# Softmax sums applied to the attention output, and the low parts of the probabilities moved to VectorE, in a fused attention and two-MLP kernel

## The chip, the cores and the metric

The kernel runs on one core of a Trainium2 chip. The metric is the device time of one execution in microseconds (us). The engines are named as in the profile: PE (TensorE, matmuls), PEld (its weight loads), DVE (VectorE), ACT (ScalarE), POOL (GpSimd) and SP (SyncE, which here only issues DMAs).

## What is computed

Attention over pooled keys, then two MLPs, each on the output of the one before. There are 2 batches of 12288 tokens with 128 channels; the keys are 768 per batch, and they serve as values too. Both hidden layers have 2048 units.

```python
kv_pool = kv.reshape(B, H // r, r, W // r, r, C).mean(axis=(2, 4))     # r = 4
k = v = kv_pool.reshape(B, -1, C) @ w_sr
s = (q @ k.transpose(0, 2, 1)) / np.sqrt(C)
s = s - s.max(-1, keepdims=True)
a = np.exp(s)
a /= a.sum(-1, keepdims=True) + 1e-09
x = (a @ v).reshape(B * S, C)
h = x @ w_in;   y1 = (h / (1 + np.exp(-1.702 * h))) @ w_out
h = np.maximum(y1 @ w_in2, 0);   y2 = (h * h) @ w_out2
```

## The kernel before

The 24576 tokens are worked on in 48 tiles of 512. Every matmul is done with split operands: a value is cast to a shorter type (its high part, `_hi`), the cast is subtracted from the value (its low part, `_lo`), and three matmuls (high by high, low by high, high by low) add up in PSUM (`three_passes`, L259 to L262). So each tensor that enters a matmul has a cast and a subtraction in its way, and the question is everywhere which engine does these two.

A tile's matmuls are 32 hidden chunks, two to a pair, 8 pairs for each MLP. For a pair PE computes the hidden values (`up`) into one of two PSUM banks; ACT reads them (`gelu`, or `rectify` and `square`) into `act_full`; DVE casts (`act_hi`, L623) and subtracts (`act_lo`, L625); PE multiplies by the second weight (`down`) three pairs later (`LAG`). `up` may be two pairs ahead of ACT, and ACT two pairs ahead of DVE.

The program is a software pipeline. Each iteration `t` has a `first_half` (8 pairs of MLP 1 for tile t+1) and a `second_half` (8 pairs of MLP 2 for tile t), and in between stands the attention of two later tiles. In the second half the scores of tile t+3 are computed in four blocks of 128 tokens, all in one PSUM bank (`s_bank`): `score`, the row maximum on DVE (`row_max`, L603), `exp` on ACT with the row's sum, the sum's reciprocal on DVE (`invert`, L608 and L611), the product of probabilities and reciprocal on POOL (`normalise`, L730), and a transpose in blocks of 32 on DVE (`turn`, L617). ACT must load another function table to change from gelu to exp and back. Then SP issues 16 DMAs (`move_turned`, L209) that carry `turned` into `pt_lo`, keys on the partitions. In the next iteration ACT casts that to `pt_hi` (`split_pt_hi`, L458, six of 128x512, behind gelu 4 to 6) and POOL subtracts (`split_pt_lo`, L744); PE multiplies with the values (`value`, six steps, from pair 7 of the first half to pair 1 of the second), and ACT copies the result x out of PSUM (`copy_x`), casts it (`split_x_hi`), and POOL subtracts (`split_x_lo`). `q` goes the same way by `split_q_hi` and `split_q_lo`.

All engines work in the order in which their instructions are written; a wait on a semaphore holds everything behind it on that engine. Semaphores count: `act_split` the pairs that DVE has split, `h_done` and `h_read` the hidden banks filled and read, and so on.

Iterations 1 to 12 do one thing more: they fetch the second batch's keys in 12 chunks. SP issues the load late in the iteration's queue (behind `store_y`), and DVE pools the chunk (`pool`, L587) behind pair 2 of the same first half. Iteration 21 projects them (`project_unit`). Ahead of iteration 0 lies a prologue: pooling and projection for batch 1, the attention of tiles 0 to 2, the splitting of the weights in 16 chunks on POOL (`split_w`), and a first half numbered -1.

## Time and profile before

| | |
|---|---|
| median of 3 runs | 2836.07 us (2835.95 to 2836.46) |
| profiled execution, its own time | 2833.78 us, span 2832.0 us |
| PE busy | 2594.9 us (92%), 11268 matmuls |
| DVE busy | 2309.3 us (82%) |
| ACT busy | 1742.4 us (62%) |
| POOL busy | 953.5 us (34%) |
| waits: DVE `pool` for its chunk | 93.8 us in 12 waits |
| waits: ACT gelu for DVE `act_lo` | 280.3 us in 170 waits |

A share of busy time is an average over the whole span. Matmuls overlap in the records: one of 128x512 is listed with 0.39 us, but the next one starts after 0.23, so the distance between starts, and not the busy time, says what PE needs. What ends an idle time stands in square brackets behind the instruction that follows it.

### The profile page before, as it was taken

The page shows a single profiled execution, that of the slowest core. Times are in us where ns is not written, and L with a number is a line of the kernel's source. Part 1 is how long each engine was busy: PE and PEld are TensorE (multiplying, and loading weights), DVE is VectorE, ACT ScalarE, POOL GpSimd, SP SyncE. Part 2 cuts the span into 40 slices and gives each one's busy share as a digit, 9 for nine tenths or more (in the row PEclk, how much of TensorE's full clock was granted, in tenths as well). Part 3 has the DMA queues.
Part 4 walks back from the last instruction along what each step waited for, and adds up shares of the span by engine and source line. Part 5 has one row for each costly group of instructions (what it writes and reads, how often), then busy time and mean ns, then how long its engine had stood idle before and what let it go on. Part 6 is the DMA issues. An engine that isn't in the chain of part 4 may idle for free.

```text
span 2832.0 us, 35948 instructions
## 1 busy us (share of the span) xinstructions
PE 2594.9 (92%) x11268; PEld 2119.0 (75%) x11268; DVE 2309.3 (82%) x2388; ACT 1742.4 (62%) x2168; POOL 953.5 (34%) x612
## 2 busy tenths in 40 slices
PE   4688888887888999999999999999999999999999
PEld 3477777776777777777787777777777777877787
DVE  5477778777877888888888888888888888888886
ACT  2255566655556666666666566666666666666676
POOL 4633222222322334324333433333343324333320
PEclk8899999999999999999999999999999999999999
DMA  4211111121111121111111111211111121112000
GB/s 161 75 38 37 37 37 37 44 58 46 37 37 37 30 59 30 30 40 49 30 30 50 39 30 30 59 30 30 41 48 30 30 53 36 30 33 56 26 27 12
DMA packets 179501, 117.92 MB, mean 42 GB/s; under 512 B 14480, under 2 KB 162064, under 8 KB 179472
## 3 DMA queue, kind: packets, MB, share of 16 engines
q1 hardware_dynamic: 178320, 114.09, 14.8%
q10 hardware_dynamic: 1152, 3.47, 0.3%
q8 instruction: 15, 0.25, 0.0%
q14 instruction: 14, 0.11, 0.0%
HBM read 29.43 MB, written 12.58 MB: 15 GB/s over the span
## 4 chain that ended last, share of the span: by engine, by line
PE 28%; DVE 25%; issue 18%; SPq 15%; ACT 8%; DMA 5%; POOL 1%; DVEq 0%; ACTq 0%
SPq L209 15%; DVE act_hi L623 13%; DVE act_lo L625 4%; PE h_bank L260 4%; PE h_bank L262 4%; PE h_bank L261 4%; DVE neg_max L603 3%; PE yx_bank L260 3%; DVE turned L617 3%; PE yx_bank L262 3%; PE yx_bank L261 3%; DMA pt_lo<-turned 2%; ACT act_full L485 2%; DMA kv_late<-kv_t 2%; PE y_bank L260 2%
## 5 line engine op out<-in xcount | busy, mean ns | idle before, releaser
L625 DVE TENSOR_TENSOR act_lo<-act_full,act_hi 128x1024 fp32r<-128x1024 f32 x768 | 1093.0, 1423 | 26.5
L623 DVE CAST act_hi<-act_full 128x1024 fp32r<-128x1024 f32 x768 | 807.5, 1051 | 236.9 <-ACT act_full L485 149.0
L474 ACT ACTIVATE act_full<-h_bank 128x1024 f32<-128x1024 f32 x384 | 393.5, 1025 | 410.9 <-DVE act_lo L625 280.3
L260 PE MATMUL h_bank<-in_hi,w_hi 128*128 128x512 f32 x1536 | 607.4, 395 | 14.1 <-issue 8.2
L730 POOL TENSOR_TENSOR probs<-probs,inv_sum 128x768 f32<-128x768 f32 x192 | 303.2, 1580 | 930.4 <-DVE inv_sum L611 930.3
L261 PE MATMUL h_bank<-in_hi,w_lo 128*128 128x512 f32 x1536 | 605.5, 394 | 0.0
L262 PE MATMUL h_bank<-in_lo,w_hi 128*128 128x512 f32 x1536 | 604.7, 394 | 0.0
L744 POOL TENSOR_TENSOR pt_lo<-pt_lo,pt_hi 128x512 fp32r<-128x512 f32 x288 | 486.1, 1719 | 349.1 <-ACT pt_hi L458 349.1
L480 ACT ACTIVATE relu<-h_bank 128x1024 f32<-128x1024 f32 x384 | 391.8, 1020 | 59.8 <-PE h_bank L262 56.5
L485 ACT ACTIVATE act_full<-relu 128x1024 f32<-128x1024 f32 x384 | 407.8, 1062 | 21.3 <-DVE act_lo L625 11.7
L260 PE MATMUL y_bank<-act_hi,w_hi 128*128 128x512 f32 x768 | 308.5, 402 | 87.4 <-DVE act_lo L625 83.6
L260 PEld LDWEIGHTS h_bank<-in_hi,w_hi 128*128 128x128 f32 x1536 | 292.2, 190 | 74.6 <-issue 15.7
L262 PEld LDWEIGHTS h_bank<-in_lo,w_hi 128*128 128x128 f32 x1536 | 292.0, 190 | 63.4
L260 PE MATMUL yx_bank<-act_hi,w_hi 128*128 128x512 f32 x768 | 308.4, 402 | 27.2 <-DVE act_lo L625 22.3
L261 PEld LDWEIGHTS h_bank<-in_hi,w_lo 128*128 128x128 f32 x1536 | 292.5, 190 | 54.5
L262 PE MATMUL y_bank<-act_lo,w_hi 128*128 128x512 f32 x768 | 306.4, 399 | 0.0
L261 PE MATMUL y_bank<-act_hi,w_lo 128*128 128x512 f32 x768 | 305.9, 398 | 0.0
L262 PE MATMUL yx_bank<-act_lo,w_hi 128*128 128x512 f32 x768 | 300.2, 391 | 0.0
L261 PE MATMUL yx_bank<-act_hi,w_lo 128*128 128x512 f32 x768 | 300.1, 391 | 0.0
L451 ACT ACTIVATE probs<-s_bank,neg_max 128x768 f32<-128x768 f32 x184 | 166.2, 903 | 190.4 <-DVE neg_max L603 189.9
L260 PEld LDWEIGHTS y_bank<-act_hi,w_hi 128*128 128x128 f32 x768 | 148.0, 193 | 124.5 <-DVE act_lo L625 88.6
L451 ACT ACT_TABLE_LOAD x45 | 57.7, 1283 | 261.7 <-DVE neg_max L603 261.7
(82 smaller groups left out, 2963.5 us busy)
## 6 DMA issues: line engine op xcount, KB each, us to landing
pt_lo<-turned SPq DMA_DIRECT2D x768, 96.0 KB, 2.2
y_t<-y_out SPq DMA_DIRECT2D x48, 256.0 KB, 3.1
q_raw<-q_t SPq DMA_DIRECT2D x47, 256.0 KB, 3.0
kv_late<-kv_t SPq DMA_DIRECT2D x12, 512.0 KB, 5.0
relu<-w_all SPq DMA_DIRECT2D x8, 256.0 KB, 7.8
probs<-kv_t SPq DMA_DIRECT2D x2, 512.0 KB, 10.4
turned<-kv_t ACTq DMA_DIRECT2D x2, 512.0 KB, 15.0
w_raw<-w_all SPq DMA_DIRECT2D x4, 256.0 KB, 5.3
```

The source lines that it names most:

```text
L209: sp.dma_start(dst, src[:, :, g, :]).then_inc(turned_in, 16)
L260: nc.tensor.matmul(out, w_parts[0], m_parts[0], start=start, stop=False)
L261: nc.tensor.matmul(out, w_parts[1], m_parts[0], start=False, stop=False)
L262: return nc.tensor.matmul(out, w_parts[0], m_parts[1], start=False, stop=stop)
L451: nc.scalar.activation(probs[:, j, :].rearrange("p (h k) -> p h k", h=2), view, ACT.Exp, bias=neg_max[:, j:j + 1], accum_out=row_sum[:, j: ...
L474: nc.scalar.activation(act_full[:, p % 2, :], h_bank[p % 2][:, :], ACT.Gelu_apprx_sigmoid)\
L480: nc.scalar.activation(relu[:, p % 2, :], h_bank[p % 2][:, :], ACT.Relu).then_inc(h_read, 1)
L485: nc.scalar.activation(act_full[:, p % 2, :], relu[:, p % 2, :], ACT.Square)\
L623: nc.vector.tensor_copy(act_hi[p % 4][:, :], act_full[:, p % 2, :]).then_inc(act_hi_done, 1)
L625: nc.vector.tensor_tensor(act_lo[p % 4][:, :], act_full[:, p % 2, :], act_hi[p % 4][:, :].bitcast(F32), ALU.subtract).then_inc(act_split, 1)
L730: nc.gpsimd.tensor_tensor(probs[:, j, :], probs[:, j, :], inv_sum[:, j:j + 1].to_broadcast([128, KEYS]), ALU.mult)\
L744: nc.gpsimd.tensor_tensor(pt_lo[:, c, :], pt_lo[:, c, :].bitcast(F32), pt_hi[:, c, :].bitcast(F32), ALU.subtract).then_inc(pt_lo_done, 1)
```

## The change

- `normalise` is gone. `turn` transposes the bare exponentials as soon as `exp` is done. The four reciprocals of a tile are made at once (`invert(a)`, at the start of the next first half), written by SP to a row in DRAM (`spread_inv`: 512 numbers, 4 bytes apart from their neighbours on the partition side) and read back onto all partitions (`fetch_inv`). In the place of ACT's `copy_x`, DVE's `scale_x` multiplies x by them on its way out of PSUM.
- `split_pt_lo` goes from POOL to DVE, in three instructions of 128x1024 behind pairs 4, 5 and 6; ACT's `split_pt_hi` is three instructions too, behind gelu 5, 6 and 7. The first `value` step comes one half pair later, the last at the start of pair 2.
- `row_max` of the first score block moves ahead of the splitting of pair 7.
- The chunks of the second batch are fetched one iteration ahead of their pooling.
- `split_q_hi` moves from the next first half into the second half; `y1_hi` goes behind gelu 0; some waits are written in another order.
- Prologue: another order of banks, of weight splitting on POOL and of loads on SP; ACT issues 8 of the 16 moves of tile 0.
- `ACT_HI` is empty: its branch (`act_hi_too`, `act_hi_act_done`) issues nothing, and DVE casts all pairs, as before.

```diff
+ACT_HI = ()
...
-probs_done = sem("probs_done")
+inv_out = sem("inv_out")
+inv_in = sem("inv_in")
...
+    body(1, 0, 0, load=True)
+    with eng.Fori(2, 1 + KV_CHUNKS) as t:
+        body(t, 0, 0, load=True, chunk=True)
+    body(1 + KV_CHUNKS, 0, 0, chunk=True)
...
-    def move_turned(a):
+    def spread_inv(a):
+
+        sp.wait_ge(inv_sum_done, a + 1)
+        positive(sp, inv_in, 16 * a)
+        sp.dma_start(inv_row[0, :].rearrange("(s p) -> p s", p=128), inv_sum[:, :],
+                     allow_slow_non_contiguous=True).then_inc(inv_out, 16)
+
+    def fetch_inv(a):
+        sp.wait_ge(inv_out, 16 * (a + 1))
+        positive(sp, x_copied, a)
+        sp.dma_start(inv_b[:, :], inv_row[0, :].partition_broadcast(128)).then_inc(inv_in, 16)
+
+    def move_turned(a, groups=range(GROUPS)):
+        spread_inv(a)
         sp.wait_ge(turned_done, SUB * a + SUB)
         positive(sp, x_done, a)
...
+        for i in groups:
+            move(sp, i)
+        fetch_inv(a)
...
-    move_turned(0)
+    move_turned(0, (0, 1))
     load_q(2)
-    load_w(8)
-    load_w(9)
+    for n in range(8, 14):
+        load_w(n)
...
     move_turned(1)
-    load_q(3)
-    for n in range(10, W_CHUNKS):
-        load_w(n)
...
+    move_turned(2)
...
+        if scores is not None and not last_scores:
             load_q(t + 4)
         if not (isinstance(t, int) and t == 0):
             store_y(t - 1)
-        if chunk:
+        if load:
             sp.wait_ge(pooled_done, KV_CHUNKS - 1 + t)
             load_kv(1, t - 1, KV_CHUNKS, kv_late[:, :])
...
+        if scores is not None:
+            move_turned(t + 3)
...
-        pe.wait_ge(pt_lo_done, KC * a + c + 1)
+        if c % 2 == 0:
+            pe.wait_ge(pt_lo_done, KC // 2 * a + c // 2 + 1)
...
     def early_values(p, e):
-        if 4 <= p <= 6 and e < 2:
-            value(1, 2 * (p - 4) + e, 0)
+        if p in (5, 6):
+            value(1, 3 * (p - 5) + e, 0)
...
-            if values is not None and p == PAIRS - 1 and e != 1:
-                value(t + 2, e // 2, values)
+            if values is not None and (p, e) == (PAIRS - 1, 2):
+                value(t + 2, 0, values)
 
         def between_second(p, e):
-            if values is not None and p <= 1 and e != 1:
-                value(t + 2, 2 + 2 * p + e // 2, values)
             if scores is not None and (p, e) in ((0, 0), (1, 1), (3, 0), (5, 0)):
                 j = {0: 0, 1: 1, 3: 2, 5: 3}[p]
                 score(t + 3, j, score_view(s_bank), SUB * (t + 3) + j)
+            if values is not None and e != 1 and 1 <= 2 * p + e // 2 + 1 <= 5:
+                value(t + 2, 2 * p + e // 2 + 1, values)
...
     def exp(a, j, view):
+        positive(act, turned_done, SUB * (a - 1) + j + 1)
+        if j == 0:
+            positive(act, guard_done, a)
         act.wait_ge(neg_max_done, SUB * a + j + 1)
-        positive(act, turned_done, SUB * (a - 1) + j + 1)
...
-    def copy_x(a):
-        act.wait_ge(x_done, a + 1)
-        positive(act, x_lo_done, a)
-        nc.scalar.activation(x_full[:, :], yx_bank[:, :], ACT.Copy).then_inc(x_copied, 1)
...
     def gelu(p, n):
+        positive(act, act_split, n - 1)
         act.wait_ge(h_done, n + 1)
-        positive(act, act_split, n - 1)
...
-        if not alone and not first:
-            y1_hi(t, first_pair(t - 1, PAIRS - 1), second_pair(t - 1, PAIRS - 1), in_hi[1][:, :])
...
+                if p == 4:
+                    split_pt_hi(1, 0)
+                    split_pt_hi(1, 2)
+                if p == 5:
+                    split_pt_hi(1, 4)
+                if p == 2:
+                    split_q_hi(3)
...
+            if first and p == 2:
+                y1_hi(0, PAIRS - 1, PAIRS - 1, in_hi[1][:, :])
+            elif not first and p == 0:
+                y1_hi(t, first_pair(t - 1, PAIRS - 1), second_pair(t - 1, PAIRS - 1), in_hi[1][:, :])
+            elif not first and p == 2:
+                copy_y2(t - 1)
+            if values is not None and p == 5:
+                split_pt_hi(t + 2, 0)
...
+            if values is not None and p >= 6:
+                split_pt_hi(t + 2, 2 * (p - 5))
         if alone:
-            copy_x(1)
             split_x_hi(1, 0, 0)
...
-            if p == 2 and values is not None:
+            if p == 1 and values is not None:
                 split_x_hi(t + 2, first_pair(t, PAIRS), 0)
+            if p == 4 and scores is not None and not last_scores:
+                split_q_hi(t + 4)
...
-    for c in range(KC):
+        if a == 0:
+            act.wait_ge(turned_done, SUB)
+            move(act, 2)
+            move(act, 3)
+    for c in range(0, KC, 2):
         split_pt_hi(0, c)
...
+        if j == 2:
+            split_x_hi(0, 0, 1)
...
-    def invert(a, j):
+    def invert(a):
+        dve.wait_ge(exp_done, SUB * a + SUB)
+        nc.vector.tensor_scalar(guarded[:, :], row_sum[:, :], EPS, None, ALU.add).then_inc(guard_done, 1)
+        dve.wait_ge(guard_done, a + 1)
+        positive(dve, inv_out, 16 * a)
+        nc.vector.reciprocal(inv_sum[:, :], guarded[:, :]).then_inc(inv_sum_done, 1)
...
-    def turn(a, j):
-        dve.wait_ge(probs_done, SUB * a + j + 1)
         if j == 0:
             positive(dve, turned_in, MOVES * a)
         nc.vector.transpose(turned[:, :, j, :],
                             probs[:, j, :].rearrange("p (b u) -> p b u", u=32)).then_inc(turned_done, 1)
...
+    def split_pt_lo(a, c):
+        dve.wait_ge(pt_hi_done, KC // 2 * a + c // 2 + 1)
+        nc.vector.tensor_tensor(pt_lo[:, c:c + 2, :], pt_lo[:, c:c + 2, :].bitcast(F32),
+                                pt_hi[:, c:c + 2, :].bitcast(F32), ALU.subtract).then_inc(pt_lo_done, 1)
+
+    def scale_x(a):
+        dve.wait_ge(x_done, a + 1)
+        dve.wait_ge(inv_in, 16 * (a + 1))
+        positive(dve, x_lo_done, a)
+        natural = [part.rearrange("c (i s u) -> c i s u", s=SUB, u=32) for part in (x_full[:, :], yx_bank[:, :])]
+        nc.vector.tensor_tensor(natural[0], natural[1],
+                                inv_b[:, :].rearrange("c (s i u) -> c i s u", s=SUB, u=32),
+                                ALU.mult).then_inc(x_copied, 1)
...
-    def first_half(t, chunk=False, project=False):
+    def first_half(t, values, scores, chunk=False, project=False):
         alone = isinstance(t, int) and t < 0
         first = isinstance(t, int) and t == 0
+        if not alone and values is not None and not first:
+            invert(t + 2)
         for p in range(PAIRS):
+            if p == PAIRS - 1 and not alone:
+                if scores is not None:
+                    row_max(t + 3, 0, score_view(s_bank))
             split_gelu(t, p)
...
+            if alone:
+                if p == 4:
+                    split_pt_lo(1, 0)
+                    split_pt_lo(1, 2)
+                if p == 5:
+                    split_pt_lo(1, 4)
+                    turn(2, 0)
+                if p == 6:
+                    turn(2, 1)
+                    scale_x(1)
...
             if chunk and p == 2:
-                pool(KV_CHUNKS, kv_late[:, :], t, t - 1)
...
+                pool(KV_CHUNKS, kv_late[:, :], t - 1, t - 2)
+            if values is not None and p >= 4 and p < 7:
+                split_pt_lo(t + 2, 2 * (p - 4))
+        if alone:
+            turn(2, 2)
+            turn(2, 3)
+            invert(2)
...
-        if scores is None:
...
-        row_max(a, 0, view)
-        invert(a, 0)
-        split_square(t, 0)
-        row_max(a, 1, view)
-        turn(a, 0)
-        invert(a, 1)
-        split_square(t, 1)
-        row_max(a, 2, view)
-        split_square(t, 2)
-        turn(a, 1)
-        invert(a, 2)
-        split_square(t, 3)
-        split_square(t, 4)
-        row_max(a, 3, view)
-        turn(a, 2)
-        split_square(t, 5)
-        invert(a, 3)
-        split_square(t, 6)
-        turn(a, 3)
-        split_square(t, 7)
+        for p in range(PAIRS):
+            if p == 1:
+                if scores is not None:
+                    row_max(a, 1, view)
+                    turn(a, 0)
+                if values is not None:
+                    scale_x(t + 2)
+                if scores is not None:
+                    turn(a, 1)
+            if p == 2 and scores is not None:
+                row_max(a, 2, view)
+            if p == 3 and scores is not None:
+                turn(a, 2)
+            if p == 5 and scores is not None:
+                row_max(a, 3, view)
+            if p == 6 and scores is not None:
+                turn(a, 3)
+            split_square(t, p)
...
     for j in range(SUB):
         row_max(0, j, early_scores[j % 3])
         if j >= 1:
-            invert(0, j - 1)
-        if j >= 2:
...
+            turn(0, j - 1)
     turn(0, SUB - 1)
-    for j in range(1, SUB):
+    invert(0)
+    for j in range(SUB):
         row_max(1, j, early_scores[(SUB + j) % 3])
...
+    invert(1)
+    for j in range(3):
         row_max(2, j, early_scores[(2 * SUB + j) % 3])
...
+    for c in range(0, KC, 2):
+        split_pt_lo(0, c)
+    turn(1, 0)
+    turn(1, 1)
+    scale_x(0)
+    turn(1, 2)
+    turn(1, 3)
+    row_max(2, 3, early_scores[(2 * SUB + 3) % 3])
...
-    def normalise(a, j):
-        pool.wait_ge(inv_sum_done, SUB * a + j + 1)
-        nc.gpsimd.tensor_tensor(probs[:, j, :], probs[:, j, :],
-                                inv_sum[:, j:j + 1].to_broadcast([128, KEYS]), ALU.mult)\
-            .then_inc(probs_done, 1)
...
-    def split_pt_lo(a, c):
-        pool.wait_ge(pt_hi_done, KC * a + c + 1)
-        nc.gpsimd.tensor_tensor(pt_lo[:, c, :], pt_lo[:, c, :].bitcast(F32),
-                                pt_hi[:, c, :].bitcast(F32), ALU.subtract).then_inc(pt_lo_done, 1)
...
     split_q_lo(0)
-    for j in range(SUB):
-        normalise(0, j)
+    split_w(0)
+    split_w(1)
     split_q_lo(1)
...
-    def iteration(t, values, scores, chunk=False, project=False):
-        if scores is not None and not (isinstance(t, int) and t == 0):
-            split_q_lo(t + 3)
+
+    def iteration(t, values, scores, load=False, chunk=False, project=False, last_scores=False):
         if values is not None:
-            for c in range(KC):
-                split_pt_lo(t + 2, c)
-        for j in range(SUB):
-            if scores is not None:
-                normalise(t + 3, j)
-            if j == 1 and values is not None:
-                split_x_lo(t + 2, 0)
+            split_x_lo(t + 2, 0)
+        if scores is not None and not last_scores:
+            split_q_lo(t + 4)
```

## Rows read from the trace of the kernel before

**Rows 1.** The page: busy time of each engine, and the clock of TensorE in 40 slices

```profile
PE 2594.9 (92%) x11268; PEld 2119.0 (75%) x11268; DVE 2309.3 (82%) x2388; ACT 1742.4 (62%) x2168; POOL 953.5 (34%) x612
...
PEclk8899999999999999999999999999999999999999
```

**Rows 2.** Windows view, one tile of the steady part: us, busy per engine, PEclk, DMA

```profile
1288.00:1343.50 55.50, 53.10 (x235) 43.23 (x235) 48.00 (x49) 36.20 (x45) 19.49 (x13) 1.00 0.14 38
```

**Rows 3.** Timeline of PE, one steady tile: start us, us, what, [idle before <-its releaser]

```profile
1719.65 0.39 PE L260 MATMUL y_bank<-act_hi,w_hi 128*128 128x512 f32 x1
...
1728.27 0.40 PE L262 MATMUL y_bank<-act_lo,w_hi 128*128 128x512 f32 x1
...
1739.67 0.39 PE L262 MATMUL y_bank<-act_lo,w_hi 128*128 128x512 f32 x1
1741.80 0.44 PE L260 MATMUL s_bank<-k_hi,q_hi 128*128 128x384 f32 x1 [1.74 <-ACT probs L451]
...
1767.28 0.39 PE L262 MATMUL h_bank<-in_lo,w_hi 128*128 128x512 f32 x1
1768.21 0.50 PE L260 MATMUL yx_bank<-act_hi,w_hi 128*128 128x512 f32 x1 [0.55 <-DVE act_lo L625]
```

**Rows 4.** Timeline of DVE, the same tile

```profile
1722.58 0.69 DVE L623 CAST act_hi<-act_full 128x1024 fp32r<-128x1024 f32 x1
...
1727.60 1.74 DVE L623 CAST act_hi<-act_full 128x1024 fp32r<-128x1024 f32 x1 [1.22 <-ACT act_full L474]
1729.38 2.21 DVE L625 TENSOR_TENSOR act_lo<-act_full,act_hi 128x1024 fp32r<-128x1024 f32 x1
...
1738.40 0.95 DVE L603 TENSOR_REDUCE neg_max<-s_bank 128x1 f32<-128x768 f32 x1
...
1769.65 1.23 DVE L625 TENSOR_TENSOR act_lo<-act_full,act_hi 128x1024 fp32r<-128x1024 f32 x1
```

**Rows 5.** Timeline of POOL, the same tile

```profile
1726.22 10.46 POOL L744 TENSOR_TENSOR pt_lo<-pt_lo,pt_hi 128x512 fp32r<-128x512 f32 x6 [5.37 <-ACT pt_hi L458]
```

**Rows 6.** Timeline of ACT, the same tile

```profile
1725.51 1.15 ACT L458 ACTIVATE pt_hi<-pt_lo 128x512 fp32r<-128x512 f32 x2 [1.73 <-DMA pt_lo<-turned]
...
1739.46 1.28 ACT L451 ACT_TABLE_LOAD   x1 [6.76 <-DVE neg_max L603]
```

**Rows 7.** Timeline of SP's queue, the next tile (SPq: the issuing of DMAs)

```profile
1769.07 10.35 SPq L209 DMA_DIRECT2D pt_lo<-turned  x16
```

**Rows 8.** Instructions grouped by line and shape: busy us, mean ns, idle before

```profile
L744 POOL TENSOR_TENSOR pt_lo<-pt_lo,pt_hi 128x512 fp32r<-128x512 f32 x288 | 486.1, 1719 | 349.1 <-ACT pt_hi L458 349.1
...
L730 POOL TENSOR_TENSOR probs<-probs,inv_sum 128x768 f32<-128x768 f32 x192 | 303.2, 1580 | 930.4 <-DVE inv_sum L611 930.3
```

**Rows 9.** Waits from 202 to 945 us: total us, times, longest

```profile
DVE pooled L587 <- DMA kv_late<-kv_t: 93.8, 12, 8.3
...
PE y_bank L260 <- DVE act_lo L625: 83.6, 12, 7.5
```

**Rows 10.** Timelines of DVE and of SP's queue in one tile of that stretch

```profile
454.53 1.22 DVE L587 TENSOR_REDUCE pooled<-kv_late 128x1024 f32 x1 [7.64 <-DMA kv_late<-kv_t]
...
449.59 0.34 SPq L186 DMA_DIRECT2D kv_late<-kv_t  x1
```

**Rows 11.** Timeline of DVE: the low part of y1 in iterations 1 and 45

```profile
192.50 0.68 DVE L637 TENSOR_TENSOR in_lo<-y_bank,in_hi 128x512 fp32r<-128x512 f32 x1
...
2716.26 0.68 DVE L637 TENSOR_TENSOR in_lo<-y_bank,in_hi 128x512 fp32r<-128x512 f32 x1
```

**Rows 12.** Timelines of PE and of SP's queue in the prologue

```profile
61.20 0.69 PE L260 MATMUL h_bank<-k_hi,q_hi 128*128 128x384 f32 x1 [12.75 <-POOL q_lo L725]
...
75.73 0.76 PE L260 MATMUL h_bank<-in_hi,w_hi 128*128 128x512 f32 x1 [4.61 <-issue]
...
123.57 0.76 PE L260 MATMUL h_bank<-in_hi,w_hi 128*128 128x512 f32 x1 [3.59 <-issue]
...
45.71 10.45 SPq L209 DMA_DIRECT2D pt_lo<-turned  x16
```

More of the change, by code:

```diff
@@ L623, in split @@
                 nc.vector.tensor_copy(act_hi[p % 4][:, :], act_full[:, p % 2, :]).then_inc(act_hi_done, 1)
-                dve.wait_ge(act_hi_done, n + 1)
-                nc.vector.tensor_tensor(act_lo[p % 4][:, :], act_full[:, p % 2, :],
-                                        act_hi[p % 4][:, :].bitcast(F32), ALU.subtract).then_inc(act_split, 1)
+                dve.wait_ge(act_hi_done, halves + 1)
+                low(p, n)
             def split_gelu(t, p):
                 n = first_pair(t, p)
-                split(p, n, h_read, n + 1)
+                if p in ACT_HI and not (isinstance(t, int) and t < 0):
+                    dve.wait_ge(act_hi_act_done, len(ACT_HI) * t + ACT_HI.index(p) + 1)
+                    low(p, n)
+                else:
+                    own = sum(f not in ACT_HI for f in range(p))
+                    halves = p if isinstance(t, int) and t < 0 else (2 * PAIRS - len(ACT_HI)) * t + PAIRS + own
+                    split(p, n, halves, h_read, n + 1)
             def split_square(t, p):
-                split(p, second_pair(t, p), square_done, PAIRS * t + p + 1)
+                halves = (2 * PAIRS - len(ACT_HI)) * t + (2 * PAIRS - len(ACT_HI)) + p
+                if isinstance(t, int) and t == TILES - 1:
+                    halves -= PAIRS - len(ACT_HI)
+                split(p, second_pair(t, p), halves, square_done, PAIRS * t + p + 1)
             def y1_lo(t, hi, lo):
@@ new lines, in second_half @@
+                for p in range(PAIRS):
[9 more added lines that the diff above has]
+                        row_max(a, 2, view)
+                    if p == 3 and scores is not None:
+                        turn(a, 2)
[4 more added lines that the diff above has]
+                    split_square(t, p)
+                    if p == 4 and isinstance(t, int) and t == TILES - 2:
+                        y1_lo(TILES - 1, in_hi[0][:, :], in_lo[0][:, :])
```

176 lines of the change are left out of this document (62 added, 114 removed).

## The prediction

> **What bounds the kernel now.** I read the page first. PE is busy 92% and DVE 82%, and TensorE's clock is granted in full in all slices but two at the start [rows 1], so the steady tiles are limited by order and not by the clock. Next the windows of one steady tile: it takes 55.50 us, with DVE busy for 48.0 of them and POOL for 19.5 [rows 2]. Listed busy time overstates PE, so I went to its timeline: 39 matmuls of 512 columns start from 1719.65 to 1728.27, 38 steps of 0.227 us [rows 3]. A tile has 192 such for the MLPs, 18 for the values and 24 of 384 columns for the scores: 210 x 0.227 + 24 x 0.170 = 51.8 us. So PE stands idle for 3.7 us of each tile. Two places hold most of it [rows 3]: score block 1 starts 2.13 us after the matmul before it, 1.90 lost, and waits for exp of block 0, since all blocks share one bank; a `down` at 1768.21 loses 0.70 waiting for DVE. The remaining 1.1 is many short restarts.
>
> Why is exp 0 late? Its row maximum starts at 1738.40 [rows 4], behind the splitting of pair 7, and ACT's table load begins only when it is there, at 1739.46 [rows 6]. And DVE is late because of POOL: beside POOL's six `pt_lo` from 1726.22 to 1736.68 [rows 5] a cast takes 1.74 us and a subtraction 2.21, where the same instructions take 0.69 and 1.23 with POOL idle [rows 4].
>
> A second kind of tile stands in iterations 1 to 12. DVE waits there 93.8 us in 12 waits for `kv_late`, and PE 83.6 us for DVE [rows 9]: the load is issued at 449.59 and DVE's pooling starts at 454.53 after 7.64 us idle [rows 10]. The marks of y1's low part (L637, one a tile) measure both kinds: from 192.50 to 2716.26 [rows 11] are 44 iterations, 2523.8 us, 57.4 on average. The third part is the prologue: PE starts the first MLP at 75.73 and iteration 0 at 123.57 [rows 12], 48 us for a half tile whose 96 matmuls need 22.
>
> **The change, part by part.** *POOL's work.* `normalise` (192 x 1.58 us) and `pt_lo` (288 x 1.72) leave POOL [rows 8]: 4 x 1.58 + 6 x 1.72 = 16.6 of its 19.5 us a tile. Only one q and one x subtraction are left, both in the second half. DVE's collisions go with it. Its new sum is 16 pairs x (0.69 + 1.23) = 30.7, three `pt_lo` of the act_lo shape 3 x 1.23 = 3.7, eight row maxima and turns at 0.95 = 7.6 [rows 4], y1 and `scale_x` at 0.68 [rows 11] = 1.4, the reciprocals 0.3, and two collisions left, (1.74 - 0.69) x 2 = 2.1: 45.8 us against 48.0, in spite of 5 us of added work. That is under PE's 51.8, so DVE is no bound by its sum; what counts is whether its order holds PE up.
>
> *The first half, in order.* The moves start now when turn 3 ends, 1769.07, and take 10.35 us to issue [rows 7]. In the new order turn 3 stands ahead of pairs 6 and 7. The last `act_lo` of the half, which now ends at 1770.8 [rows 4], comes about 0.9 (the turn) and 1.1 (a collision) earlier, at 1768.8, and `invert` ends at 1769.1: where the moves start today. But now `spread_inv` is issued ahead of them. No row shows a DMA of 512 single numbers. Its issue is bounded by 0.34 us, that of a 128-piece load [rows 10], and by 1.7: a move has 32 x 6 pieces of 512 bytes and costs 10.35 / 16 = 0.65 [rows 7], 512 / 192 of it is 1.7. I take the upper end, as the pieces are small as the moves' are. From issue to ACT's first `pt_hi` are 11.94 us (1769.07 less 55.5 is 1713.57, and it starts at 1725.51 [rows 6]). So it starts at 1713.6 + 1.7 + 11.94 = 1727.2; ACT has done gelu 5 by then. Behind it DVE's chain is pt_hi 1.1, pt_lo 1.2, split 5 1.9, pt_lo 1.2, split 6 1.9, pt_lo 1.2, row maximum 0.9: 9.4, ending at 1736.6, where it ends at 1739.3 now. Table load 1.28 and exp with its read 1.1 (1739.46 to 1741.80 less the load [rows 3, 6]) give 1739.0. PE is ready for block 1 at 1739.9. The 1.90 go, with 0.9 us to spare, or 2.2 if the reordered waits let the table load run early. The same walk through the second half finds each split, the y bank's release by `scale_x` and the banks read by ACT at least 1.9 us ahead of PE's need, so the 0.70 goes too. `split_q_hi` in the second half waits for score block 3, which PE has issued by then, and holds up only rectify 5, which is 2 us early. `spread_inv` and `fetch_inv` themselves are covered: x is needed half a tile after the row is back. Of the 1.1 us of short restarts I leave 0.6, since most followed the two long waits or another change of rhythm. A tile then takes 52.4 us (bounds 51.8, and 55.5 if nothing is gained).
>
> The Trainium skill ("ScalarE: Activation LUTs", section "What ACT_TABLE_LOAD costs") gives a switch of tables as 1283 ns of load and some 1380 ns of drain. The load agrees; the trace shows no drain, exp having ended its bank 2.3 us after the load began. By the page exp would be 1.4 us later, 0.5 past PE's need, and the sum would be 22 us more.
>
> *The chunks.* The load is issued an iteration ahead and takes about 5 us; the pooling, 1.22 us, fits into the first half, where DVE has 2 us free. Those 12 tiles become like the others. (If the cover failed they would keep their 7.6 us.)
>
> So 44 iterations x 52.4 = 2305.6, and 4 for the matmuls of the projection: 2309.6, a gain of 2523.8 - 2309.6 = 214.2 us.
>
> *The prologue.* Tile 2's scores wait at 61.20 after 12.75 us idle for q's low part [rows 12]: its load is queued behind 16 moves issued from 45.71 on, 10.45 us. With ACT issuing eight of them and no `normalise` in between, the load leaves about 9 us earlier. Half is given back, as the values now wait for DVE's three `pt_lo` behind row maxima: I walk to 70.3 for the first MLP matmul, 5.4 earlier (bounds 0 and 9). The half tile from there has its gelus behind another q load, its values behind POOL, and its weights split between them; the new order leaves 2 us of waiting for gelu 0 behind an exp and a table load, 4 for tile 1's moves, and 3 until x is split. 22 + 9 + 2 at the low clock with which such waits end = 33 instead of 47.8, 15 gained (bounds 5 and 20). Iteration 0 loses about 10 us over a steady tile, at the low clock and waiting for y1; I take half, 5 (bounds 0 and 6). In all 25 (5 to 35). The end has 1 us of the same gaps to give.
>
> **Sum.** Span 2832.0 - 214.2 - 25 - 1 = 2591.8; own time 1.8 more, 2593.6; the median of the runs lies 2.3 above the profiled execution's 2833.8, so 2595.9, say 2596 us.
>
> **Rivals.** *The moves come late.* DVE and ACT take their `pt` work in order with splits and gelus behind it. If the first `pt_hi` starts after about 1728.1, each further us is a us of PE idle at score block 1. That is 0.9 us later than I put it: a `spread_inv` that holds SP for over 2.6 us does it, or one whose pieces delay the moves behind them in the same queue. At 1 to 2 us a tile this is 44 to 88 us: 2640 to 2684. The Trainium skill ("DMA: Bandwidth & Descriptors", section "Specifications") speaks for it: below 512 bytes a transfer is read, modified and written. It gives no price, and no row shows such a piece. 15%.
>
> *DVE isn't relieved.* If its slow casts are not POOL's doing, DVE has 48.0 + 3.7 + 0.7 - 0.6 = 51.8 us to do with gaps of its own, and steady tiles stay at 55.5; only the chunks and the prologue gain: 44 x 3.1 = 136 us more, 2732. Against it speaks that both durations occur in one tile, and the long ones just beside POOL [rows 4, 5]. 6%.
>
> *Slower than before.* One mechanism can do it: the single-number DMA ahead of the moves. To eat 240 us it must cost 5.5 us a tile beyond the slack, so hold the moves by over 8 us, five times my upper bound. It would show 2840 to 2900. 3%. That the change doesn't do what it says can be only for the casts: `ACT_HI` is empty and DVE has all of them already, so that part is worth nothing, in every case.
>
> **Numbers.** The forecast has 74%, and 2% are left for a time below the range. Its own bounds are 2567 (51.8 a tile) to 2625 (53.0, or a prologue that gives 5). The range goes to 2680, to take in most of the first rival. This kernel can be told from no change by about 0.2%, 5.7 us; faster 96%, the same 1%, slower 3%.
>
> **What would show it.** Marks of L637 52.4 us apart in iterations 1 to 12 as in 13 to 44; no wait for `kv_late`; the cast's mean near 0.8 instead of 1.05, `act_lo` near 1.25; PE's start of score block 1 without a wait; DVE busy about 46 us a tile, ACT 35, POOL 3; iteration 0 near 104 us. I am wrong if PE waits at `value` 0 or at block 1 for `pt` work, if SP's queue shows over 2.6 us for the row of reciprocals, or if another wait takes a steady tile over 53 us.

## The result and the profile after

The changed kernel takes **2603.01 us** (2602.65 to 2605.96, 4 runs) against 2836.20 before (2835.95 to 2836.46): a ratio of 0.918, interval 0.9164 to 0.9196. The forecast was 2596, 7 us less. The profiled execution is the longest of the four, 2605.96 us with a span of 2604.2.

The page of the changed kernel, to be held against [rows 1]: the busy time of each engine, and the cast and the subtraction of the activations (count | busy us, mean ns | idle before):

```profile
PE 2529.6 (97%) x11268; PEld 2114.7 (81%) x11268; DVE 2153.4 (83%) x2292; ACT 1717.7 (66%) x1976; POOL 166.8 (6%) x132
L664 DVE TENSOR_TENSOR act_lo<-act_full,act_hi 128x1024 fp32r<-128x1024 f32 x768 | 1013.9, 1320 | 26.4
L671 DVE CAST act_hi<-act_full 128x1024 fp32r<-128x1024 f32 x768 | 553.6, 721 | 215.2 <-ACT act_full L507 125.3
```

POOL has lost 787 us, and DVE has 156 less in spite of three more subtractions a tile. The marks of y1's low part, as in [rows 11], from DVE's timeline:

```profile
179.66 0.68 DVE L693 TENSOR_TENSOR in_lo<-y_bank,in_hi 128x512 fp32r<-128x512 f32 x1
...
2487.65 0.68 DVE L693 TENSOR_TENSOR in_lo<-y_bank,in_hi 128x512 fp32r<-128x512 f32 x1
```

They split the span into three parts:

| us | before | after | gained | forecast |
|---|---|---|---|---|
| to mark 1 (prologue, iteration 0) | 192.5 | 179.7 | 12.8 | 25 |
| marks 1 to 45 (44 iterations) | 2523.8 | 2308.0 | 215.8 | 214.2 |
| behind mark 45 | 115.7 | 116.6 | -0.8 | 1 |

Two windows about one iteration long, as in [rows 2] (us, busy per engine, clock, DMA share, GB/s). The first lies in and behind iteration 22, which is late, the second where the tiles are as most are:

```profile
1300.00:1352.80 52.80, 52.33 (x235) 43.93 (x236) 45.92 (x50) 36.46 (x43) 2.79 (x2) 1.00 0.25 53
...
2122.00:2174.02 52.02, 52.02 (x236) 43.67 (x235) 44.40 (x48) 35.92 (x42) 2.59 (x2) 1.00 0.22 45
```

Here are the places of [rows 3], [rows 4] and [rows 6] in the second one, from the timelines of PE, DVE and ACT:

```profile
2138.74 0.33 PE L277 MATMUL s_bank<-k_hi,q_hi 128*128 128x384 f32 x1
...
2145.99 0.34 PE L277 MATMUL s_bank<-k_hi,q_hi 128*128 128x384 f32 x1
...
2140.14 1.22 DVE L651 TENSOR_TENSOR pt_lo<-pt_lo,pt_hi 128x1024 fp32r<-128x1024 f32 x1
2141.28 0.95 DVE L632 TENSOR_REDUCE neg_max<-s_bank 128x1 f32<-128x768 f32 x1
...
2139.54 1.28 ACT L472 ACT_TABLE_LOAD   x1
2142.26 0.91 ACT L472 ACTIVATE probs<-s_bank,neg_max 128x768 f32<-128x768 f32 x1 [1.43 <-DVE neg_max L632]
```

Score block 1 (2145.99) follows the matmul before it without a wait. Exp of block 0 starts at 2142.26, and the table was loaded ahead of the row maximum. Exp frees the bank some 1.04 us after its start, at 2143.3, so PE has 2.7 us to spare. The wait for `kv_late` is gone, and iterations 1 to 12 are now like the others.

Not all tiles are good. Iterations 2 and 10 to 13 take 52.8 to 56.3 us, iteration 22 53.9, and 27 to 34 up to 53.2 (iteration 21 takes 56.2, but it also projects the keys, and takes that long in experiment 1 too). There PE waits for the probabilities' low part. The waits between marks 1 and 45 (total us, times, longest), and then, in the timelines of PE and of SP's queue, the worst one and what was issued ahead of it:

```profile
PE yx_bank L277 <- DVE pt_lo L651: 8.9, 11, 2.5
```

```profile
824.97 0.47 PE L277 MATMUL yx_bank<-pt_hi,v_hi 128*128 128x512 f32 x1 [2.50 <-DVE pt_lo L651]
...
805.26 0.38 SPq L221 DMA_DIRECT2D inv_row<-inv_sum  x1
805.83 15.05 SPq L196 DMA_DIRECT2D pt_lo<-turned  x16
```

The prologue, as [rows 12], from the timelines of PE, SP's queue and DVE:

```profile
56.26 0.69 PE L277 MATMUL s_bank<-k_hi,q_hi 128*128 128x384 f32 x1 [10.80 <-POOL q_lo L793]
...
75.09 0.47 PE L277 MATMUL h_bank<-in_hi,w_hi 128*128 128x512 f32 x1 [1.79 <-ACT probs L472]
...
96.10 0.77 PE L277 MATMUL yx_bank<-pt_hi,v_hi 128*128 128x512 f32 x1 [8.29 <-DVE pt_lo L651]
...
115.11 0.47 PE L277 MATMUL h_bank<-in_hi,w_hi 128*128 128x512 f32 x1 [2.55 <-issue]
...
38.65 0.39 SPq L221 DMA_DIRECT2D inv_row<-inv_sum  x1
...
48.88 0.33 SPq L227 DMA_DIRECT2D inv_b<-inv_row  x1
49.26 0.43 SPq L207 DMA_DIRECT2D q_raw<-q_t  x1
...
82.09 1.09 DVE L671 CAST act_hi<-act_full 128x1024 fp32r<-128x1024 f32 x1
83.22 2.20 DVE L664 TENSOR_TENSOR act_lo<-act_full,act_hi 128x1024 fp32r<-128x1024 f32 x1
```

The write of the reciprocals is issued at 38.65, its read back only at 48.88, and q's load stands behind that. Later PE waits 8.29 us for DVE, which needs 3.3 us for a pair beside POOL's splitting of weights, where 1.9 would do.

Two questions follow: does the row of reciprocals cost the time of the late tiles, and is it the relief of POOL (my cause) that made score block 1 start in time?

### The profile page after: what moved, and what is told of

Same layout as the page of the kernel before. It is cut to its first block, busy times and chain, and to the rows that moved or that the text cites. A ratio compares the mean times of both kernels' runs of the same rounds, so it can differ in the third digit from the quotient of the medians.

```text
span 2604.2 us, 34712 instructions
## 1 busy us (share of the span) xinstructions
PE 2529.6 (97%) x11268; PEld 2114.7 (81%) x11268; DVE 2153.4 (83%) x2292; ACT 1717.7 (66%) x1976; POOL 166.8 (6%) x132
## 4 chain that ended last, share of the span: by engine, by line
PE 84%; SPq 5%; DVE 3%; DMA 3%; ACT 2%; issue 2%; ACTq 0%; DVEq 0%; POOL 0%
PE h_bank L277 12%; PE h_bank L279 12%; PE h_bank L278 11%; PE yx_bank L277 9%; PE yx_bank L279 8%; PE yx_bank L278 8%; PE y_bank L279 6%; PE y_bank L277 5%; PE y_bank L278 5%; SPq L196 5%; PE s_bank L277 2%; PE s_bank L278 2%; PE s_bank L279 2%; DMA pt_lo<-turned 2%; DVE pt_lo L651 1%
## 5 line engine op out<-in xcount | busy, mean ns | idle before, releaser
L664 DVE TENSOR_TENSOR act_lo<-act_full,act_hi 128x1024 fp32r<-128x1024 f32 x768 | 1013.9, 1320 | 26.4
L671 DVE CAST act_hi<-act_full 128x1024 fp32r<-128x1024 f32 x768 | 553.6, 721 | 215.2 <-ACT act_full L507 125.3
L277 PE MATMUL h_bank<-in_hi,w_hi 128*128 128x512 f32 x1536 | 600.9, 391 | 5.4 <-issue 2.6
L278 PE MATMUL h_bank<-in_hi,w_lo 128*128 128x512 f32 x1536 | 598.8, 390 | 0.0
L277 PE MATMUL y_bank<-act_hi,w_hi 128*128 128x512 f32 x768 | 300.2, 391 | 3.4 <-DVE in_lo L693 2.4
L277 PE MATMUL yx_bank<-act_hi,w_hi 128*128 128x512 f32 x768 | 299.0, 389 | 2.1 <-ACT w_raw L518 1.3
L651 DVE TENSOR_TENSOR pt_lo<-pt_lo,pt_hi 128x1024 fp32r<-128x1024 f32 x144 | 178.1, 1238 | 144.2 <-ACT pt_hi L479 144.2
L806 POOL TENSOR_TENSOR in_lo<-x_full,in_hi 128x512 fp32r<-128x512 f32 x48 | 68.2, 1421 | 1952.7 <-ACT in_hi L491 1952.7
L479 ACT ACTIVATE pt_hi<-pt_lo 128x1024 fp32r<-128x1024 f32 x144 | 151.4, 1053 | 60.8 <-DMA pt_lo<-turned 60.8
L646 DVE STREAM_TRANSPOSE turned<-probs 128x768 f32<-128x768 f32 x192 | 185.6, 968 | 0.2 <-ACT probs L472 0.2
```

The source lines that it names most:

```text
L277: nc.tensor.matmul(out, w_parts[0], m_parts[0], start=start, stop=False)
L278: nc.tensor.matmul(out, w_parts[1], m_parts[0], start=False, stop=False)
L479: nc.scalar.activation(pt_hi[:, c:c + 2, :], pt_lo[:, c:c + 2, :].bitcast(F32), ACT.Copy)\
L646: nc.vector.transpose(turned[:, :, j, :], probs[:, j, :].rearrange("p (b u) -> p b u", u=32)).then_inc(turned_done, 1)
L651: nc.vector.tensor_tensor(pt_lo[:, c:c + 2, :], pt_lo[:, c:c + 2, :].bitcast(F32), pt_hi[:, c:c + 2, :].bitcast(F32), ALU.subtract).then_i ...
L664: nc.vector.tensor_tensor(act_lo[p % 4][:, :], act_full[:, p % 2, :], act_hi[p % 4][:, :].bitcast(F32), ALU.subtract).then_inc(act_split, 1)
```

## The experiments

Kernels with the same idea are told together. "A tile" is the distance of two marks in the steady part, "44 iterations" that from mark 1 to mark 45.

**1. The row of reciprocals in runs of 16 bytes.** The changed kernel, with another order of the 512 numbers in DRAM, so that a partition's four lie side by side:

```diff
-  inv_row[0, :].rearrange("(s p) -> p s", p=128)
+  inv_row[0, :].rearrange("(p s) -> p s", p=128)
...
-  inv_b[:, :].rearrange("c (s i u) -> c i s u", s=SUB, u=32)
+  inv_b[:, :].rearrange("c (i u s) -> c i s u", s=SUB, u=32)
```

> The changed kernel, but the reciprocals are written to DRAM as 128 runs of 16 bytes instead of 512 single numbers (and read back in that order). Theory A: the 512 small writes hold up the moves behind them in the same queues, which is why the first pt_hi comes more than 12.7 us after the mark of y1 in some 15 tiles (up to 15.4) and those tiles take 52.5 to 56.3 us instead of 52.02. Then the row's DMA lands in under 5 us instead of 8.1 in the median, every steady tile takes 52.0 to 52.1, and the time falls by 10 to 15 us. Rival B: the moves are late for another reason (drift of the DMAs against each other, refresh, the longer queue of the row's read): the late tiles stay and the time changes by under 3 us.

Measured: **2587.55 us** (2584.94 to 2588.65), ratio 0.9124 (0.9109 to 0.9139). The DMA view's rows for the write (KB each, median us to landing), the changed kernel's first, then this one's, and behind them this one's timeline of PE in the prologue:

```profile
inv_row<-inv_sum SPq DMA_DIRECT2D x48, 2.0 KB, 8.1
```

```profile
inv_row<-inv_sum SPq DMA_DIRECT2D x48, 2.0 KB, 1.4
```

```profile
51.96 0.69 PE L277 MATMUL s_bank<-k_hi,q_hi 128*128 128x384 f32 x1 [6.72 <-POOL q_lo L793]
```

The same 2 KB land 6.7 us sooner. The 44 iterations take 2294.0 us (14.0 less), nearly every tile 52.02, and the scores of tile 2 start 4.3 us earlier (51.96, where it was 56.26). Theory A is borne out (15.5 us, where I gave 10 to 15). So the late tiles and part of the prologue were the pieces of 4 bytes: issuing them is cheap, but what is queued behind them lands late. The edit makes the pieces larger and, with it, four times fewer; which of the two counts isn't shown.

**2. The chunk's load an iteration ahead, alone, in the kernel before.** The loads stay in iterations 1 to 12, the pooling goes to 2 to 13.

```diff
-        pool(KV_CHUNKS, kv_late[:, :], t, t - 1)
+        pool(KV_CHUNKS, kv_late[:, :], t - 1, t - 2)
...
-    if chunk:
+    if load:
```

> The kernel before with one part of the change alone: the second batch's chunks are loaded one iteration ahead of their pooling. Theory A: the 7.6 us of DVE's wait in 12 tiles go, these tiles fall from 62.1 to the 55.5 us of the others, 12 x 6.6 = 79 us less, 2757. Rival B: DVE, at 48 us of work and 1.2 for the pooling, is held up by the next thing (the moves, POOL), and half or less of it is gained: 2790 to 2800.

Measured: 2764.77 us, ratio 0.9754 (0.9737 to 0.977). The 44 iterations go from 2523.8 to 2454.4, the tiles that pool a chunk from 62.1 to 56.4. This is nearer to theory A (2757) than to B; the 0.9 us by which these tiles stay above 55.5 is what A left out.

Iteration 1 of this run shows one thing more. It pools no chunk and is written outside the loops, and there ACT loads exp's table before the row maximum of block 0 instead of behind it. ACT's and DVE's timelines:

```profile
208.04 1.28 ACT L452 ACT_TABLE_LOAD   x1
...
213.71 0.95 DVE L604 TENSOR_REDUCE neg_max<-s_bank 128x1 f32<-128x768 f32 x1
...
214.70 0.90 ACT L452 ACTIVATE probs<-s_bank,neg_max 128x768 f32<-128x768 f32 x1 [5.37 <-DVE neg_max L604]
```

Exp starts 0.99 us behind the maximum's start, where it takes 2.36 elsewhere. PE loses 0.42 us at block 1 instead of 1.90, and the iteration takes 54.24 us instead of 55.5. So the early table load alone is worth 1.3 us of a tile of the kernel before.

**3. Row maximum 0 ahead of the splitting of pair 7, alone, in the kernel before.** This is the experiment on the cause: POOL keeps `normalise` and `pt_lo`, and DVE's collisions stay.

```diff
     for p in range(PAIRS):
+        if p == PAIRS - 1 and scores is not None:
+            row_max(t + 3, 0, score_view(s_bank))
         split_gelu(t, p)
...
-        row_max(a, 0, view)
```

> The kernel before with one part of the change alone: the row maximum of score block 0 stands ahead of the splitting of pair 7 instead of behind it. Theory A (POOL's relief is needed): the 1.90 us of PE idle at score block 1 go, since the maximum comes 1.9 to 2.9 us earlier, but the collisions with POOL stay and the next wait keeps part of it: a steady tile falls from 55.5 to 53.6 to 54.5, the time to 2750 to 2790. Rival B (order is everything): the tile falls to under 53 us by this line alone, 2730 or less. Rival C: nothing is gained, as the exp is then held by something else, 2836.

Measured: **2733.79 us**, ratio 0.9645 (0.9629 to 0.9661). A tile takes 52.55 us instead of 55.5. A window of one tile, DVE's and ACT's timelines in it:

```profile
1500.00:1552.50 52.50, 52.34 (x236) 43.51 (x235) 47.09 (x50) 36.21 (x45) 19.51 (x12) 1.00 0.15 40
```

```profile
1526.91 2.20 DVE L625 TENSOR_TENSOR act_lo<-act_full,act_hi 128x1024 fp32r<-128x1024 f32 x1
1529.03 0.94 DVE L603 TENSOR_REDUCE neg_max<-s_bank 128x1 f32<-128x768 f32 x1
...
1530.09 1.28 ACT L451 ACT_TABLE_LOAD   x1 [3.80 <-DVE neg_max L603]
1531.39 0.91 ACT L451 ACTIVATE probs<-s_bank,neg_max 128x768 f32<-128x768 f32 x1
```

POOL is busy as before and `act_lo` beside it still takes 2.20 us, yet the wait is gone. Theory A, that DVE had to be relieved of POOL first, falls, and B (under 53 us a tile) holds: one line moved in DVE's order does nearly all of what I had put down to the whole move of work. Of the 0.70 us that a `down` of the second MLP lost in [rows 3], 0.4 are left; in 1 and 7 they are gone too.

**4. Both order edits together in the kernel before.** The edits of 2 and 3.

> The kernel before with two parts of the change: the chunks loaded an iteration ahead and the row maximum of block 0 ahead of pair 7's splitting. Probabilities are still scaled on POOL, and POOL still makes their low parts. Theory A: the two add up. Tiles of chunks 61.3 to 53.5, the others 52.55, so 2733.8 - 12 x 7.8 = 2640; then all but 25 us of what the changed kernel gains over the kernel's steady tiles needs no work moved between engines. Rival B: with PE faster DVE, slowed by POOL, becomes the limit in the tiles that pool a chunk (55 or more): 2660.

Measured: **2637.8 us**, ratio 0.9301 (0.9285 to 0.9316); 44 iterations 2327.2, tiles of 53.5 with a chunk and 52.55 without. Theory A is borne out. Two edits of order, and no work moved to another engine, give 198 of the change's 233 us. Of what is left, the profiled executions put 19.2 us into the 44 iterations (33.2 with runs of 16 bytes) and 13.6 ahead of mark 1. Which of the remaining edits gives the part in the iterations, `normalise` off POOL or PE's and ACT's orders, was not tried. Together they give 196.6 us in the 44 iterations, more than 69.4 and 101.7 apart: while a tile waits for its chunk, an early maximum gives it less (61.3 us in 3).

**5. The changed kernel with the maximum late again.** The call moves back to the head of the second half.

```diff
-        if p == PAIRS - 1 and not alone and scores is not None:
-            row_max(t + 3, 0, score_view(s_bank))
...
     for p in range(PAIRS):
+        if p == 0 and scores is not None:
+            row_max(a, 0, view)
```

> The changed kernel with the row maximum of block 0 put back behind the splitting of pair 7. In the changed kernel exp 0 ends 2.7 us before PE needs the bank, and the maximum comes 1.9 us later here. Theory A (the sum of the forecast): the tiles with early moves lose nothing, those with late moves lose up to 2 us each: 0 to 20 us in all, 2603 to 2623. Rival B: the place of this maximum is the main cause of the gain: 1.9 us a tile come back, 2685.

Measured: 2658.42 us, ratio 0.9383 (0.9367 to 0.9398): 55 us lost, between the two expectations. A wait that had been gone is back (PE, total, times, longest):

```profile
PE s_bank L277 <- ACT probs L472: 37.9, 28, 2.8
```

But the tiles are of two kinds, 51.9 to 52.3 in 17 iterations where the moves land in time and 52.5 to 58 where they land later, so this run mixes the maximum with the row of 4-byte pieces. The next one takes those away.

**6. Runs of 16 bytes and the maximum late.** The edits of 1 and 5.

> The changed kernel with the reciprocals written in runs of 16 bytes, and the row maximum of block 0 behind the splitting of pair 7 as in the kernel before. With timely moves. Theory A: POOL's relief and the early maximum are two remedies for the same 1.9 us, each enough by itself: steady tiles at 52.0 to 52.3, 2587 to 2600. Rival B: the early maximum is needed even so: tiles at 53 to 54, 2630 or more.

Measured: 2611.43 us, ratio 0.9212 (0.9197 to 0.9227), between the two expectations. A tile takes 52.25 to 52.5 us, against 52.02 with the maximum early. The 44 iterations take 22.0 us more than in 1. About half of it lies in six iterations of 53.3 to 55.0 us (1, 2, 13, 14, 22 and 44); in 1, 13 and 44 the table load stands behind the maximum again. ACT's and PE's timelines in one:

```profile
1777.28 0.90 ACT L472 ACTIVATE probs<-s_bank,neg_max 128x768 f32<-128x768 f32 x1 [3.52 <-DVE neg_max L632]
...
1777.85 0.39 PE L279 MATMUL y_bank<-act_lo,w_hi 128*128 128x512 f32 x1
1778.33 0.44 PE L277 MATMUL s_bank<-k_hi,q_hi 128*128 128x384 f32 x1
```

Exp releases the bank 1.05 us after its start and PE loses 0.25. So in the changed kernel the other edits together, POOL's relief, the early table load and PE's order, are nearly a second remedy; they lack the last quarter of a microsecond in most tiles (and in the timely tiles of 5 not even that).

**7. `pt_lo` back on POOL, maximum early.** Runs of 16 bytes; in the loop POOL makes the three subtractions of 128x1024.

```diff
-            if values is not None and p >= 4 and p < 7:
-                split_pt_lo(t + 2, 2 * (p - 4))
...
         if values is not None:
+            for c in range(0, KC, 2):
+                split_pt_lo(t + 2, c)
```

> The changed kernel with runs of 16 bytes, but in the loop the low parts of the probabilities are made by POOL again (three instructions of 128x1024); x is still scaled instead of the probabilities. Theory A: order matters and not POOL's load: DVE's casts beside them go back to 1.8 us, its free time covers them, and a tile takes 52.0 to 52.6: 2587 to 2612. Rival B: the collisions hold DVE up where PE waits: 53.5 or more a tile, 2650.

Measured: 2587.56 us, ratio 0.9128 (0.9113 to 0.9143), the same as 1, and 44 iterations in 2293.9 us (1: 2294.0): theory A. The window of a tile and DVE's timeline in one:

```profile
1500.00:1552.00 52.00, 52.00 (x236) 43.66 (x235) 46.05 (x45) 35.78 (x41) 11.97 (x5) 1.00 0.17 45
```

```profile
1542.08 2.04 DVE L671 CAST act_hi<-act_full 128x1024 fp32r<-128x1024 f32 x1 [0.77 <-ACT act_full L496]
1544.16 3.32 DVE L664 TENSOR_TENSOR act_lo<-act_full,act_hi 128x1024 fp32r<-128x1024 f32 x1
1547.40 0.94 DVE L632 TENSOR_REDUCE neg_max<-s_bank 128x1 f32<-128x768 f32 x1
```

The collisions are longer than in the kernel before (3.32 us for what takes 1.23 alone) and cost nothing. With the maximum early, it doesn't matter which engine makes `pt_lo`.

**8. `pt_lo` on POOL and the maximum late.** The edits of 7 and 5: the fourth corner of the square.

> This is the changed kernel with the reciprocals in runs of 16 bytes, the subtraction of pt_lo back on POOL, and row maximum 0 back behind the splitting of pair 7: the fourth corner of a square whose other three took 52.02 us a steady tile (maximum early, pt_lo on either engine) and 52.3 (maximum late, pt_lo on DVE). The kernel before has maximum late, pt_lo and normalise on POOL, and takes 55.5. Theory A, the collision of pt_lo on POOL with DVE's casts is what made the late maximum harmful: the tile is back at 54 to 55.5 us, the run at 2690 to 2750 us, with PE waiting at score block 1 for exp of block 0 for 1.5 to 3 us, and row maximum 0 at 18.5 us or more behind pair 7's predecessor as in the kernel before. Theory B, normalise was the burden and pt_lo on POOL is harmless with a late maximum too: 52.3 to 52.6 us a tile, 2610 to 2630 us. Against a full return to 55.5 speaks that the reordered waits let ACT load its table before the maximum is there, which is worth up to 1.3 us of the 2.

Measured: 2675.40 us, ratio 0.9432 (0.9416 to 0.9448); a tile 53.75 us, 44 iterations 2377.9. Timelines of DVE, ACT and PE in one tile:

```profile
1822.71 0.95 DVE L632 TENSOR_REDUCE neg_max<-s_bank 128x1 f32<-128x768 f32 x1
...
1823.70 0.90 ACT L472 ACTIVATE probs<-s_bank,neg_max 128x768 f32<-128x768 f32 x1 [5.70 <-DVE neg_max L632]
...
1824.74 0.44 PE L277 MATMUL s_bank<-k_hi,q_hi 128*128 128x384 f32 x1 [1.43 <-ACT probs L472]
```

The tile lies between the theories, nearer to A's 54 to 55.5. The collision matters when the maximum stands behind it, but not with the 3.5 us of the kernel before. Six kernels measured from the start of score block 0 on PE show why. PE could start block 1 after 6.56 us in the kernel before (24.65 - 16.19 = 8.46, less the 1.90 lost) and after 7.25 in the changed order; exp holds the bank for 1.04 from its start, so it must start by 5.5 and 6.2:

| kernel | row max 0 starts | exp 0 starts | must start by | late | a tile |
|---|---|---|---|---|---|
| before | 5.06 | 7.42 | 5.5 | 1.9 | 55.5 |
| before, max early (3) | 2.05 | 4.41 | 5.5 | - | 52.55 |
| max late, `pt_lo` on POOL (8) | 6.80 | 7.79 | 6.2 | 1.6 | 53.75 |
| max late, `pt_lo` on DVE (6) | 5.47 | 6.45 | 6.2 | 0.25 | 52.25 to 52.5 |
| max early, `pt_lo` on POOL (7) | 2.47 | 3.45 | 6.2 | - | 52.02 |
| max early, `pt_lo` on DVE (1) | 2.51 | 3.50 | 6.2 | - | 52.02 |

The lateness of 1.9 us had four cures. The early maximum is worth 3.0 us (5.06 to 2.05; 5.47 to 2.51), and 4.3 where `pt_lo` is on POOL in the changed order (6.80 to 2.47). The table load ahead of the maximum is worth 1.4 (from its start to exp's 2.36 and then 0.98; iteration 1 of 2 shows it in the kernel before). `pt_lo` off POOL is worth 1.3 (6.80 to 5.47), and PE's other order 0.7. Against these stands that in the changed order with the maximum late it starts 1.7 later behind block 0 (5.06 to 6.80). There the first `pt_hi` comes 10.6 us behind the mark instead of 8.35, and block 0 itself 15.2 instead of 16.2; no run takes the two apart. The first cure suffices alone, as 3 shows. The other three leave 1.9 - 1.4 - 1.3 - 0.7 + 1.7 = 0.2 late. This sum must come out, since its terms are differences between the rows of the table; 0.7 and 1.7 are shown only in this way.

**9. POOL's last six weight chunks later.** The kernel of 1, with these splits behind the prologue's first half instead of ahead of tile 1's x, where they collide with DVE:

```diff
-    for n in range(10, W_CHUNKS):
-        split_w(n)
     split_x_lo(1, 0)
+    for n in range(10, W_CHUNKS):
+        split_w(n)
```

> The changed kernel with runs of 16 bytes, and in the prologue POOL splits the last six pieces of the weights behind the low part of tile 1's x instead of ahead of it. Theory A: the 8.3 us that PE waits for the first pt_lo of tile 1 (at 96 us) come from the collisions of DVE's splits with these weight splits (3.25 us a pair instead of 1.9); without them DVE is through by some 87 us, and 5 to 8 us are gained, 2580 to 2583. Rival B: the wait is tile 1's moves (landed at some 87): under 3 us gained. Rival C: the weights come late for iteration 0, and the time rises.

Measured: **2583.79 us** (2582.76 to 2585.54), ratio 0.9113 (0.9098 to 0.9129), the shortest of all kernels here. PE's timeline:

```profile
85.83 0.77 PE L277 MATMUL yx_bank<-pt_hi,v_hi 128*128 128x512 f32 x1 [4.63 <-DVE pt_lo L651]
...
104.97 0.47 PE L277 MATMUL h_bank<-in_hi,w_hi 128*128 128x512 f32 x1 [3.92 <-issue]
...
119.83 0.80 PE L277 MATMUL y_bank<-act_hi,w_hi 128*128 128x512 f32 x1 [4.18 <-DVE in_lo L693]
```

The wait for `pt_lo`, 8.28 to 8.30 us in every changed kernel with the splits in the old place, is 4.63; iteration 0 starts at 104.97 instead of 110.36. It isn't tile 1's moves (rival B) that keep the rest: ACT starts `pt_hi` at 81.78, and DVE, busy without a gap since 74.04, comes to `pt_lo` only at 84.47. So DVE's own order, five pairs ahead of `pt_lo`, is what is left. But the splits now run beside iteration 0, and the wait for y1's low part grows from 2.41 to 4.18 us. In the median 3.8 us are left, less than theory A's 5 to 8 and hardly more than what separates the prologues of the kernels with no edit there: mark 1 is at 175.6 in 1, 171.5 in 7 and 173.4 in 6, and at 171.2 here. The shorter wait is shown; the size of the gain is known to a few us only.

## Why the prediction was right, and where it was not

**The steady tile** came as forecast: 52.02 us in most, 52.4 foretold, and 2308.0 us for the 44 iterations, 2309.6 foretold. The good agreement is partly luck. The waits were cured better than I had it (2.7 us to spare at block 1, where I gave 0.9, or 2.2 with an early load), and of "the 1.1 of short restarts I leave 0.6" only 0.2 stayed. Against that the late tiles took 14.0 us (experiment 1).

**The cause** is the step that failed. "DVE is late because of POOL" is true of the durations, and 8 against 6 shows 1.3 us of it. But I drew the gain from it, and the early row maximum stood in my walk as one item among seven. Experiment 3 gives 2.95 of the 3.5 us a tile with POOL untouched, and 7 shows that the subtraction's move to DVE is worth nothing beside it. What I had for that in [rows 4] was enough: the maximum starts at 1738.40 right behind the splitting of pair 7, and what stands directly ahead of it is worth 1.9 us or more by the two durations there. I should have priced each edit alone against the 1.9 us, before adding them up. The rival "DVE isn't relieved" made the same mistake: it let a steady tile stay at 55.5 us though the maximum would have been early in it too.

**The chunks** were right: in the changed kernel no wait for `kv_late` is left, and tiles with a chunk are like the others. Alone the edit gives 69.4 us in the 44 iterations (2).

**The row of reciprocals.** Its issue was bounded by 0.34 and 1.7 us, I took the upper, and it was 0.38: the lower. The cost lay in a number that I did not bound: its landing, 8.1 us, and that of the moves behind it. I had the mechanism, "pieces that delay the moves behind them in the same queue", as the first rival, at 1 to 2 us a tile. It came true in some 13 tiles, 14.0 us in all. Most tiles bear it since the first `pt_hi` may start up to about 12.7 us behind the mark before PE waits, and comes at 10.7 when nothing delays it. The Trainium skill ("DMA: Bandwidth & Descriptors", section "Specifications") was the right hint: below 512 bytes a transfer doesn't reach the line's rate and is read, modified and written. But both forms here are under 512 bytes, 4 and 16, and they differ by 6.7 us in landing, which the threshold alone doesn't tell. No run shows whether the reading and writing is what costs here.

**The prologue** is where the 7 us of the median went, and a little more: 12.8 us gained, 25 foretold (the profiled execution of the changed kernel lies 3.0 above its median, which takes part of the 12 off again). Two terms were mis-sized; the third, iteration 0 itself, gave 4.4 us (from 123.57 to mark 1 68.9 before, from 115.11 64.5 after), 5 foretold. The first MLP matmul came at 75.09, foretold 70.3. With runs of 16 bytes it comes at 69.89, so the walk came out and lacked only the landing, which holds `fetch_inv` and with it q's load on SP. (What the pieces of 4 bytes cost there isn't steady: in 5, which has them too, the matmul comes at 72.37.) And the first half from there takes 40.0 us, foretold 33. I counted its waits and left out that POOL's splitting of weights stands beside DVE's casts there, although [rows 4, 5] had just shown me what that does: a pair takes 3.3 us instead of 1.9, and PE waits 8.29. Experiment 9 gives 3.65 of this wait back. The Trainium skill ("SBUF — State Buffer", section "Who interferes with whom") has the rule that I should have applied to every stretch in which both engines work: the two share a pair of SBUF ports, and the sharing is an exclusive lock. A DVE instruction with two SBUF inputs contends with a POOL instruction that reads SBUF, and beside a DVE instruction in a 2-port mode whoever issues first keeps the pair for the whole instruction. The traces agree as far as durations tell (the subtraction's 1.23 becomes 2.20, and 3.32 beside POOL's longer instructions).

**The table load.** I weighed a drain of some 1380 ns behind it, by the rule of the Trainium skill ("ScalarE: Activation LUTs", section "What ACT_TABLE_LOAD costs"). No run shows one: in experiment 3 the load starts at 1530.09, takes 1.28, and exp starts at 1531.39. Nor is there one ahead of the load: in the changed kernel an activation ends at 802.85, the load back to gelu's table runs from 802.87 to 804.15, and gelu starts at 804.17. What I gave only as a possibility, that the load runs ahead of the maximum, happened in 40 of the 44 iterations. In 1, 13, 21 and 44 it stands behind it.

**A bound.** The 2625 us that I gave for 53.0 us a tile don't follow from my sum, 0.6 us more in 44 tiles being 26 on 2596, or 2622. Nothing hangs on it.

**Slower than before** had 3%; of its mechanism nothing came near to 8 us a tile: the latest first `pt_hi` was 4.7 us late.

## What to carry to other kernels

A wait on the path is a lateness of so many microseconds, and each edit of the chain that ends in it has its own worth; price them one at a time against that lateness, cheapest first. Here a moved line cured what a moved workload cured again. An added DMA must be bounded by its landing and by what is queued behind it, not by its issue; and when two engines have been seen to collide in one stretch, look at once for the other stretches in which both have work.

## What the hardware showed that was not expected

- A DMA of 512 pieces of 4 bytes landed after 8.1 us in the median (128 pieces of 16 bytes: 1.4). Both were issued in 0.33 to 0.38 us. Behind the first kind the moves landed so late in some iterations that the first `pt_hi` came up to 4.7 us later (15.4 us behind the mark instead of 10.7). The issue of the moves, 10.35 us as a rule, took 12.5 to 15.05 in four iterations; with runs of 16 bytes it took 12.1 at most. Why these iterations and not the others was not found.
- An ACT table load can run ahead of the semaphore wait of its activation, or behind it. In the loops of the kernel before, where the wait for the row maximum is written first, it waits for the maximum, [6.76] in [rows 6]. In the loops of the changed kernel, with that wait written last, it starts 1.7 us before the maximum (2139.54 and 2141.28). In iterations written outside a loop it is the other way round: with the wait written last the load stands behind the maximum (iterations 1, 13, 21 and 44 of the changed kernel), and with the wait written first ahead of it (iteration 21 of the kernel before, 1 and 21 of experiment 2). So the order of the waits alone doesn't decide it, and no run changed that order by itself.
- DVE's subtraction of 128x1024 takes 1.23 us alone, 2.20 beside POOL's instructions of 128x512 and 3.32 beside those of 128x1024; the cast 0.69, 1.74 and 2.04 (up to 2.9 in 8).
